# A fused attention and two-layer feed-forward kernel on one core: heads' values in float32 column tiles, transposes by pairs of heads, unsplit scores in two tiles, other tile widths

### What does this kernel compute?

```
scores = q @ k.T / 8                      # 4 x 8 heads, 576 x 576, depth 64
keep only scores >= rowmax - tau          # tau = 0.02
attn = exp(scores - rowmax) / (sum + 1e-9);  a = attn @ v
x = a, heads side by side                 # 2304 x 512
h = x @ w_in                              # 512 -> 2048
y = (h * tanh(softplus(h))) @ w_out       # 2048 -> 512
out = (silu(y @ w_gate) * (y @ w_val)) @ w_out2   # 512 -> 1536 -> 512
```

### What was edited?

- The tiles are 320, 448, 512, 512 and 512 wide. The pieces are 320 | 256, 192 | 384, 128 | 448, 64 | 512.
- Chunks are numbered by pair: `CHUNK` is (pair, block), the two heads' queries follow one another, and `tpose` transposes a pair's blocks in groups of at most four (`groups_of`, `turns_of`). A mixed chunk is transposed once.
- `values` of all tiles are float32, with the two heads in two column halves. In tile 0 it goes key block by key block (five parts of a pair), later in one step for a pair. Its result has both heads in place; `x_copy` (ScalarE) takes it out.
- `p_high`, `p_low`, `v_high`, `v_low`, `head_shift` and `head_add` are gone. The transposed blocks are copied by ScalarE or, in every other turn after tile 0, by VectorE (`copied_on_vector`), into `p_f`, which holds one pair (two in tile 0).
- In tiles 0 and 1 (`WHOLE_TILES`) q and k are not split: scores are float32 matmuls in row halves, and a mixed chunk has one for each head in 64 of the columns. In tile 1 this takes the place of the split scores.
- Values are loaded in two DMAs for each head in every tile, into four slots; in the list of steps `load_v` stands ahead of `load_qk`. The first raw weights follow `load_qk` of head 3 in place of `load_v` of head 2.
- `low_on_vector` leaves the first seven `w_low` to GpSimd.
- A few costs of the plan are others.

```diff
-TILES = (384, 448, 512, 512, 448)
+TILES = (320, 448, 512, 512, 512)
...
+def blocks_of(J):
+    return 2 * queries(2 * J) // P
+def groups_of(J):
+    n = blocks_of(J)
+    return [range(n)] if n <= 4 else [range((n + 1) // 2), range((n + 1) // 2, n)]
+def turns_of(J):
+    turns = []
+    for group in groups_of(J):
+        if len(group) <= 2:
+            turns += [(group, (0, 1)), (group, (2, 3)), (group, (4,))]
+        else:
+            turns += [(group, (key,)) for key in range(KC)]
+    return turns
...
+WHOLE_TILES = 2
+def parts(J):
+    return KC if J < ALONE_PAIRS else 1
+def copied_on_vector(T):
+    return T >= TURN0[ALONE_PAIRS] and T % 2 == 0
...
 def low_on_vector(r):
-    return r % 2 == 1
+    return r % 2 == 1 and r >= W_RING
...
+            add("SP", 0.8, 2, ("load_v", H), (("values", before // 2, parts(before // 2) - 1) if before >= 0 else None, 0.1))
+            if whole:
+                before = H - SLOTS if alone else H - 2 if woven(H) >= 2 else -1
+                add("SP", 0.8, 2, ("load_qk", H), (("scores", last_chunk(before)) if before >= 0 else None, 0.1))
...
+            before = J - (2 if alone else 1)
+            held = ("values", before, parts(before) - 1) if before >= (0 if alone else ALONE_PAIRS) else None
...
+                on, time = ("DVE", 0.00101) if copied_on_vector(TURN0[J] + i) else ("ACT", 0.00084)
+                add(on, 0.17 + time * cols, 4 if alone else 2, ("p_copy", J, i), (("tpose", J, i), 0.3), (held, 0.3))
...
-                raw_free = ("w_low", RAW[r - W_RAW]) if r >= W_RAW else ("load_v", 2)
+                raw_free = ("w_low", RAW[r - W_RAW]) if r >= W_RAW else ("load_qk", 3)
...
+                if 2 * J < WHOLE_HEADS:
                     for half in range(2):
                         rows = slice(half * DH, (half + 1) * DH)
+                        for H in heads_in(C):
+                            q, k = qk_of(H)
+                            left = n * (H % 2)
+                            q0, q1 = max(b * P, left), min((b + 1) * P, left + n)
+                            last = nc.tensor.matmul(s_banks(C)[q0 - b * P:q1 - b * P, half, :], q[rows, q0 - left:q1 - left],
+                                                    k[rows, half * HALF:(half + 1) * HALF], start=True, stop=True)
...
+            def tpose(J, i):
+                group, keys = turns_of(J)[i]
...
+                pe.wait_ge(norm_done, FIRST[J] + group[-1] + 1)
+                x_wait(USE0[J] + i)
+                to = turned(J, i)
+                for c, key in enumerate(keys):
+                    for at, b in enumerate(group):
+                        p = p_t[:, (FIRST[J] + b) % P_SLOTS, KEY0[key]:KEY0[key] + P]
+                        last = nc.tensor.transpose(to[:, c, at * P:(at + 1) * P], p, ident)
...
+            def values(J, part):
...
+                for key in keys:
                     for e in range(2):
+                        last = nc.tensor.matmul(to[e * DH:(e + 1) * DH, 0:n], v_f[:, (2 * J + e) % SLOTS, key, :],
+                                                p[:, key, e * n:(e + 1) * n], start=key == 0, stop=key == KC - 1)
...
-            def v_high(H):
-            def p_high(H, i):
-            def head_shift(H):
...
+            def p_copy(J, i):
+                group, keys = turns_of(J)[i]
+                before = J - (2 if J < ALONE_PAIRS else 1)
+                if before >= (0 if J < ALONE_PAIRS else ALONE_PAIRS):
+                    act.wait_ge(pair_done, before + 1)
+                act.wait_ge(t_filled, TURN0[J] + i + 1)
...
+            def x_copy(J):
+                tile, _, _, n, col = piece_of(2 * J)
+                act.wait_ge(pair_done, J + 1)
+                if tile > 1:
+                    act.wait_ge(x_lo_ready, DC * (tile - 2) + J % PAIRS + 1)
+                from_ps = x_bank(USE0[J] + len(turns_of(J)))
+                act.activation(x_raw[:, J % PAIRS, col:col + n], from_ps[:, 0:n], ACT.Copy).then_inc(x_copied, 1)
...
-            def p_low(H, i):
-            def head_add(H):
...
-            def v_low(H):
```

More of the change, by code:

```diff
@@ L213, in attention @@
         alone = tile == 0
+        whole = tile < WHOLE_TILES
         near = 0.15 if alone else 0.5
@@ L241, in attention @@
                     pace = unit_end(UNITS * (tile - 1) + int(PACE * UNITS * (C - first) / (last - first)))
-                if alone:
-                    add("PE", 0.6, 0, ("scores", C), (("q_scaled", H), near), (("mask", C - 2), near))
-                else:
-                    add("PE", 1.06 if e < 0 else 0.53, 1, ("scores", C), (("q_low", H), near), (("k_low", H), near),
-                        (("mask", C - 2), near), (pace, 0.0))
+                ends = []
+                for H in heads_in(C):
+                    ends += [(("q_scaled", H), near), (("q_low", H), near), (("k_low", H), near)]
@@ L247, in attention @@
+                time = (0.6 if alone else 0.7) if whole else 0.53 * len(heads_in(C))
+                add("PE", time, 0 if alone else 1, ("scores", C), (("mask", C - 2), near), (pace, 0.0), *ends)
                 add("DVE", 0.76, 5, ("rowmax", C), (("scores", C), 0.3))
-                add("POOL", 0.28, 0, ("thresh", C), (("rowmax", C), 0.1))
+                add("POOL", 0.3, 0, ("thresh", C), (("rowmax", C), 0.1))
                 add("ACT", 0.74, 1 if alone else 3, ("exp", C), (("rowmax", C), 0.1), (kept, 0.3), table="exp")
@@ new lines, in attention @@
+            if alone:
+                for key in range(KC):
+                    ends = [(("p_copy", J, i), near) for i, (_, keys) in enumerate(turns) if key in keys]
+                    add("PE", 1.1 * (n / 600 + 0.02), 0, ("values", J, key), (("load_v", 2 * J + 1), 3.0),
+                        (("x_low", 0, j - 1), near), *ends)
+                add("ACT", 0.17 + 0.00084 * n, 2, ("x_high", 0, j), (("values", J, KC - 1), 0.3))
+                add("DVE", 0.17 + 0.00101 * n, 3, ("x_low", 0, j), (("x_high", 0, j), 0.2))
@@ L273, in attention @@
                 continue
-            add("PE", 9 * matmul_time(n), 0, ("values", H), (("p_low", H, len(turns) - 1), near), (("v_low", H), near),
-                (self.x_free(USE0[H] + len(turns)), near))
-            add("ACT", 0.17 + 0.00084 * n, 2, ("head_shift", H), (("values", H), 0.3))
-            add("DVE", 0.17 + 0.00101 * n, 3, ("head_add", H), (("head_shift", H), 0.2), (("x_low", tile - 1, h // 2), 0.1))
+            ends = [(("p_copy", J, i), near) for i in range(len(turns))]
+            add("PE", 0.2 + KC * (n / 600 + 0.05), 0, ("values", J, 0), (("load_v", 2 * J + 1), 3.0),
+                (self.x_free(USE0[J] + len(turns)), near), *ends)
@@ L278, in attention @@
+            add("ACT", 0.17 + 0.00084 * n, 2, ("x_copy", J), (("values", J, 0), 0.3), (("x_low", tile - 1, j), 0.1))
         if a == LAST_OF[tile] and not alone:
```

396 lines of the change are left out of this document (151 added, 245 removed).

### What does the profiler show before the change?

How to read it: one execution, slowest core, us unless ns; L and a number is a source line. 1 busy time by engine, 2 the same in 40 slices (tenths; PEclk the granted TensorE clock), 3 DMA queues, 4 the chain that set the end, 5 groups by cost and what they waited for, 6 DMA issues and landing times.

```text
span 1150.3 us, 17455 instructions
## 1 busy us (share of the span) xinstructions
PE 1121.1 (97%) x6104; PEld 996.5 (87%) x6104; DVE 577.0 (50%) x1132; ACT 555.3 (48%) x1042; POOL 572.5 (50%) x757
## 2 busy tenths in 40 slices
PE   5889999999999999999999999999999999999998
PEld 3469999999999999888888888888888888999998
DVE  6722899982078877610686776002756551000220
ACT  6756767764565766414555565044544340321220
POOL 5739879873666666614553566045434331320220
PEclk9999999999999999999999999999999999999999
DMA  7517766767876666875554566755544446766663
GB/s 245 161 33 270 232 218 223 230 216 256 271 248 226 214 222 204 269 229 199 185 184 141 192 202 209 224 191 198 173 138 153 149 147 193 226 216 214 217 216 123
DMA packets 90150, 231.70 MB, mean 201 GB/s; under 512 B 10704, under 2 KB 28624, under 8 KB 90064
## 3 DMA queue, kind: packets, MB, share of 16 engines
q1 hardware_dynamic: 89920, 230.60, 61.5%
q10 hardware_dynamic: 144, 0.00, 0.0%
HBM read 190.19 MB, written 40.37 MB: 200 GB/s over the span
## 4 chain that ended last, share of the span: by engine, by line
PE 84%; POOL 6%; DVE 5%; issue 1%; ACT 1%; DMA 1%; SPq 1%; DVEq 0%; ACTq 0%
PE ps_m L635 22%; PE ps_m L637 22%; PE ps_m L636 22%; PE ps_x L701 6%; PE ps_s L671 2%; PE ps_s L670 2%; PE ps_x L725 2%; PE ps_x L724 2%; POOL k_lo L1046 2%; POOL p_t L1068 1%; POOL w_sp L1079 1%; DVE p_t L941 1%; DVE nmax L934 1%; DMA w_raw<-weights 1%; PE ps_s L654 1%
## 5 line engine op out<-in xcount | busy, mean ns | idle before, releaser
L635 PE MATMUL ps_m<-x_hi,w_sp 128*128 128x512 f32 (+2 forms) x800 | 301.6, 377 | 1.8 <-DVE x_lo L977 1.3
L637 PE MATMUL ps_m<-x_hi,w_sp 128*128 128x512 f32 (+2 forms) x800 | 295.8, 370 | 0.0
L636 PE MATMUL ps_m<-x_lo,w_sp 128*128 128x512 f32 (+2 forms) x800 | 295.5, 369 | 0.0
L635 PE MATMUL ps_m<-g_hi,w_sp 128*128 128x448 f32 (+2 forms) x560 | 211.5, 378 | 0.0
L637 PE MATMUL ps_m<-g_hi,w_sp 128*128 128x448 f32 (+2 forms) x560 | 207.1, 370 | 0.0
L636 PE MATMUL ps_m<-g_lo,w_sp 128*128 128x448 f32 (+2 forms) x560 | 207.1, 370 | 0.0
L941 DVE SCALAR_TENSOR_TENSOR p_t<-ps_s,thr,p_t 128x576 f32<-128x576 f32 x144 | 116.1, 815 | 120.8 <-ACT p_t L828 107.2
L635 PEld LDWEIGHTS ps_m<-x_hi,w_sp 128*128 128x128 f32 x800 | 150.3, 188 | 18.2 <-issue 2.7
L637 PEld LDWEIGHTS ps_m<-x_hi,w_sp 128*128 128x128 f32 x800 | 150.2, 188 | 18.1
L636 PEld LDWEIGHTS ps_m<-x_lo,w_sp 128*128 128x128 f32 x800 | 150.5, 188 | 15.3
L1085 POOL TENSOR_TENSOR g_lo<-g_raw,g_hi 128x448 fp32r<-128x448 f32 (+2 forms) x80 | 96.2, 1204 | 98.0 <-ACT g_hi L864 97.5
(11 more groups left out here) (64 smaller groups left out, 1643.0 us busy)
## 6 DMA issues: line engine op xcount, KB each, us to landing
w_sp<-scratch SPq DMA_DIRECT2D x238, 512.0 KB, 3.5
scratch<-w_sp SPq DMA_DIRECT2D x68, 512.0 KB, 4.1
w_raw<-weights SPq DMA_DIRECT2D x102, 256.0 KB, 4.2
k_raw<-kt SPq DMA_DIRECT2D x56, 288.0 KB, 3.7
v_raw<-v SPq DMA_DIRECT2D x56, 160.0 KB, 3.1
k_f<-kt SPq DMA_DIRECT2D x8, 288.0 KB, 4.0
out_t<-o_sb SPq DMA_DIRECT2D x8, 256.0 KB, 4.7
out_t<-o_sb SPq DMA_DIRECT2D x8, 224.0 KB, 3.3
```

The lines of the kernel that those rows point to most:

```text
L635: nc.tensor.matmul(ps, w_h, x_h, start=first, stop=False)
L636: nc.tensor.matmul(ps, w_h, x_l, start=False, stop=False)
L637: return nc.tensor.matmul(ps, w_l, x_h, start=False, stop=last)
```

### How long did it take before?

| | us |
|---|---|
| three runs | 1151.51, 1150.02, 1150.58 |
| median | 1150.58 |
| the profiled execution | 1152.15 |
| its span, first to last instruction | 1150.3 |

### What was expected?

Bound by a chain of chunks up to 76.8 us, then by TensorE's work. Terms -15.5 - 2 - 6.4 + 2.6 + 5 - 1.5 + 0.6 = -17.2 from 1152.15 gave 1134.9, as median 1133.5; range of all 1124 to 1146.

### What happened to the run time?

| | before | after |
|---|---|---|
| runs, us | 1151.51, 1150.02, 1150.58, 1149.72 | 1134.82, 1135.95, 1135.57, 1138.61 |
| median | 1150.3 | 1135.76 |
| profiled execution | 1152.15 | 1134.82 |
| its span | 1150.3 | 1133.0 |

The account below looks back on a forecast made before the run.

Parts of the forecast that it names:

- the likeliest case: Whole kernel: the forecast itself, a median of 1133.5 us with its own range 1127 to 1139, given 52%.
- first stage: Tile 0's attention before the feed-forward products: shorter in three ways, later in one, -15.5 us, bounds -9 and -24.
- feed-forward, widths: Feed-forward products: 816 move from 384 to 320 columns (-23), 816 from 448 to 512 (+19); taken as -2 us.
- scores of stage 0: Stage 0: 24 plain and 4 mixed split chunks, 17.0 us, become 28 float32 chunks at 0.69, 19.3; taken as +2.6.
- values: Attention values of all tiles in float32 column halves: +1.3 us by columns, +12.4 with a floor; taken as +5.
- (a): First stage: a pair has five chunks for six, four fewer at 2.39 us each, -9.6 us.
- (c): First stage, pace of chunks: cut blocks of values and no early `k_lo`, less three `w_low` moved to GpSimd; -2.8 us.
- (b): First stage, after the last mask: four of five key blocks precede the last copy, the last group is smaller; -4.0 us.
- (d): First stage, its start: SyncE issues head 0's values ahead of its q and k, 0.9 us lost.
- the floor: Narrow values: float32 records cost at least 0.107 us each, making values +12.4 for +5; as a rival 1143.4 us, 15%.
- The rival that every change of the array's division empties the engine: Woven stages: 56 blocks of scores and values each bare 0.165 us of tail, +9.2 us, 1142.7; 8%.
- The slower rival: After tile 0: one `p_f` makes a pair's first copy wait for the pair before; +28 us, 1161.5; 7%.

Follow-up runs that it names:

- the second profile: The changed kernel run once more with nothing altered, as base for its group: median 1135.88 us, ratio 0.9874 to the kernel before.
- the `w_low` line alone: The kernel before with one line of the change, the first seven `w_low` all on GpSimd: median 1147.65 us, ratio 0.9969.

### Why was the prediction right?

The median was said to be 1133.5 and is 1135.76, in the likeliest case's own range; by the profiled executions it was -17.2 and is -17.3. That these two agree to 0.1 us is luck: the first stage gave 3.2 us more than its term, scores and values cost more than theirs, and some 2 us of the -17.3 go with the clock. The direction and the two places, a shorter first stage and a nearly level rest, were right for the most part for the reasons given. (The kinder ends of the prediction add up to -36, not to its "about -37".)

| term, us | predicted | measured |
|---|---|---|
| first stage | -15.5 | -18.7 (-17.6 in the second profile) |
| feed-forward, widths | -2 | -2.6 |
| transposes, 60 fewer | -6.4 | the 60 are gone |
| scores of stage 0 | +2.6 | +6.0, by unit prices |
| values | +5 | +7.0, by unit prices |
| these three together | +1.2 | +4.6, by all distances |
| TensorE's idle time | -1.5, in stage 0 | -1.3 in stage 0, -0.8 in all |
| end | +0.6 | +0.1 |

All distances between starts, added up by kind from the first product to the last, are 1070.0 us before and 1071.2 after: products -2.6, idle time -0.8, all of the attention's records +4.6; with the first stage and the end that is the -17.3, to rounding. With 60 transposes at -6.4 the unit prices of scores and values make +6.6 of it, 2.0 too much. One reason is in the trace: the 0.20 for a block's ends is measured beside products, and 12 of the 52 blocks start, 14 end, at a transpose or at another attention block, where less is lost (0.06 for 0.106 where transposes follow).

*First stage.* (a) and (c) together were -12.4. In the trace 18 masks and what lies between them take 35.9 us (15.12 to 51.06) where 22 took 52.6: -16.7, 2.0 us a chunk. The two causes named in (c) carried little of it. Cutting the blocks of values left the pace alone (2.07), and with `k_lo` back in the first stage it was 2.18 for 2.08, some 2 us over the stage as (c) had it, but a quarter of the way to 2.47, and the other order of loads gave 2.18 as well. `w_low` was entered as a cost; undoing it cost 7 us, through an order that had a late load in front of `exp`.

(b) was -4.0 and is 10.2 to 7.0, -3.2, of which some belongs to the clock (0.83 and 1.00 in the two stretches), with a reason that was half wrong: four key blocks were to go before the last pair's last copy, but the last pair's values are one block of 2.9 us, and it is the pair before it that gets out of the way. (d) is there, 15.12 for 13.99; at the end nothing of it is seen, as with q and k loaded first the first product stayed.

*Scores.* The chunk was priced by a row of the first stage, where neighbours are sparse. Between feed-forward products a block costs 0.20 more. 28 chunks in 24 blocks are 18.2 + 4.8 = 23.0 for 17.0, if every end costs what one beside a product does. The four mixed chunks run their heads at once: 0.65 us, no second pass.

*Values.* The unsure part was the floor, and there is none: 71.2 us inside the blocks, against 69.8 before (nine products' runs of 0.95 to 1.83, twice for a pair). The ends make 28 x 0.20 = 5.6, so +7.0 at most. The +5 came near by luck: it was entered for a floor that isn't there, and the ends, which are, had no entry.

*The rival that every change of the array's division empties the engine* was right as to place and kind and had 0.165 us a block; the ends cost 0.20, for 52 blocks up to 10.4 us. That it did not decide the time is because the first stage gave more and the floor nothing. The rows have 0.093 and 0.106 us at the ends of a block in halves, mostly under 0.01 around blocks of split products, and TensorE's busy time fell by 3.6 us when fewer blocks carried the same records. The Trainium skill, TensorEngine Tiling (Array Packing), under Key Properties, says that the engine is drained when the tiling mode changes; by that rule the trace agrees. No run tells the division of the array from the other difference of these blocks, that they are float32 between split products; against the type as the cause speaks that transposes, float32 on the full array, have nothing ahead of them (under 0.01).

*The slower rival*, a single `p_f` that the next pair's copies wait for, did not come: TensorE waited for a copy once, 1.5 us. *DMA* was rightly left out: stage 0 moved 253 GB/s with TensorE nearly full.

*The signs named for the profile after.* The first product came 3 us before the 61 that was said, the masks stand 2.08 apart, the last stage takes 185.1, stage 0 177.5, a chunk of scores 0.69, values of 64 tokens 0.73. One sign missed: TensorE's idle time behind the first stage was to be under 3 us and is 1.76 + 1.27 + 0.40 + 0.00 + 0.07 = 3.5 by the windows.

*Where gain went.* The widths brought 10.4 us in the first stage and gave back 4.2 in the others, as the four chunks that leave the first stage, 2.1 us each there, are still TensorE's work when they are woven. Undone, the widths cost 5.6 us of the 14.5. Of the other 9, the first stage has 7.2 and what lies behind it 2.6 (9.8 in all, by the experiment's own comparison). By the profiles of the kernel with the widths of before and of the kernel before, it is 3.6 from the first product to the last: 2.5 of it is TensorE's idle time (1.7 for 4.2), 1.1 the products, and fewer transposes against dearer scores and values come to nothing.

What stays open: which single order on which engine sets the pace of 2.0 against 2.4 us, since every kernel that moved it changed the plan's whole order; and where the 3 us of the `w_low` line alone are won.

### What carries over to other kernels?

A product priced from a stretch where the engine has room must be priced again for a stretch where it has none: the ends of a block show only there. Before float32 in halves of the array takes the place of split products, count the blocks and not only the records, and put them side by side. In a kernel whose order is planned, an edit of one step changes all orders: look in each queue for a step that waits for a DMA with the chain's next step behind it, before a gain or a loss is put down to the edit.

### What did the runs show of the hardware?

- Between products of the full 128x128 array, a block of float32 matmuls on halves of it costs 0.093 us ahead and 0.106 behind, beside what lies inside it; a second chunk of scores right behind a first takes 0.48 us for the first one's 0.69.
- Twenty float32 records in column halves take 0.73 us at 64 columns and 1.24 at 128. They start two by two, 0.007 us apart, and the next two 0.058 and 0.109 later. Nine split products of 128 columns over the full array take 0.95, 0.106 each.
- After a wait of 3.7 us (64.9 to 68.6) TensorE's granted clock was 0.94 and 0.89 of full in the windows from 60 to 70 and 70 to 80 us and full from 80 us on. At half speed for these shares that is an estimated 1.7 us of lost clock on top of the wait.
